# Sink transposes in other score banks, halves of a low part, later weight quarters, and logits fetched by DMA in a fused attention and two-MoE kernel

**Profiler page.** How to read it: one execution, slowest core, us unless ns; L and a number is a source line. 1 busy time by engine, 2 the same in 40 slices (tenths; PEclk the granted TensorE clock), 3 DMA queues, 4 the chain that set the end, 5 groups by cost and what they waited for, 6 DMA issues and landing times.

```text
span 616.1 us, 13243 instructions
## 1 busy us (share of the span) xinstructions
PE 600.3 (97%) x4717; PEld 507.4 (82%) x4717; DVE 418.7 (68%) x1332; ACT 290.6 (47%) x692; POOL 321.8 (52%) x281
## 2 busy tenths in 40 slices
PE   8999999999999999999999999999999999999995
PEld 6676679989899899989987887777777889888894
DVE  4667662333246619999898998888956767667670
ACT  5999993333323333332332224243336755567540
POOL 8666762554465546555456652000085876667741
PEclk9999999999999999999999999999999999999999
DMA  9323373333554364454214151412569578876500
GB/s 288 104 81 121 116 271 100 104 103 103 184 159 127 114 207 136 128 184 135 70 36 143 53 189 47 155 52 68 205 237 381 195 223 283 298 254 251 173 27 26
DMA packets 76096, 94.36 MB, mean 153 GB/s; under 512 B 4448, under 2 KB 53888, under 8 KB 75392
## 3 DMA queue, kind: packets, MB, share of 16 engines
q1 hardware_dynamic: 73696, 86.82, 43.1%
q0 software_dynamic: 2048, 6.29, 3.2%
q10 hardware_dynamic: 288, 0.41, 0.2%
HBM read 87.16 MB, written 6.34 MB: 152 GB/s over the span
## 4 chain that ended last, share of the span: by engine, by line
PE 86%; DVE 7%; issue 3%; ACT 2%; DMA 0%; POOL 0%; DVEq 0%; ACTq 0%; POOLq 0%
PE bank L1293 14%; PE bank L1295 13%; PE bank L1294 13%; PE bank L1420 13%; PE bank L1521 8%; PE bank L1544 4%; PE bank L1523 4%; PE bank L1280 3%; PE bank L1214 2%; PE bank L1306 2%; PE bank L1230 2%; PE bank L1371 1%; ACT pe_sb L684 1%; PE bank L1462 1%; PE bank L1503 1%
## 5 line engine op out<-in xcount | busy, mean ns | idle before, releaser
L541 POOL TENSOR_TENSOR wl_ab<-raw_ab,wh_ab 128x1024 fp32r<-128x1024 f32 x46 | 110.1, 2394 | 109.5 <-ACT wh_ab L656 109.5
L1293 PE MATMUL bank<-xh,wh_ab 128*128 128x384 f32 x384 | 131.7, 343 | 0.0
L1295 PE MATMUL bank<-xh,wl_ab 128*128 128x384 f32 x384 | 128.7, 335 | 0.0
L1294 PE MATMUL bank<-xl,wh_ab 128*128 128x384 f32 x384 | 128.6, 335 | 0.0
L612 POOL TENSOR_TENSOR w2l<-w_raw,w2h 128x1024 fp32r<-128x1024 f32 x32 | 75.7, 2393 | 36.9 <-DVE w1l L1099 36.7
L670 ACT ACTIVATE hid<-bank 128x384 f32<-128x384 f32 x48 | 23.6, 491 | 145.9 <-PE bank L1295 145.9
L1293 PEld LDWEIGHTS bank<-xh,wh_ab 128*128 128x128 f32 x384 | 72.0, 188 | 8.0 <-issue 6.2
L986 DVE TENSOR_TENSOR hid<-hid,bank 128x384 f32<-128x384 f32 x48 | 26.6, 554 | 75.2 <-ACT hid L670 75.2
L1521 PE MATMUL bank<-xg,w1h 128*128 128x384 f32 x256 | 73.7, 359 | 1.6 <-issue 1.4
L1294 PEld LDWEIGHTS bank<-xl,wh_ab 128*128 128x128 f32 x384 | 72.1, 188 | 0.0
L1295 PEld LDWEIGHTS bank<-xh,wl_ab 128*128 128x128 f32 x384 | 72.1, 188 | 0.0
(11 more groups left out here) (166 smaller groups left out, 1240.5 us busy)
## 6 DMA issues: line engine op xcount, KB each, us to landing
w_sb<-in_moe_w_dram SPq DMA_DIRECT2D x8, 2048.0 KB, 9.2
w_raw<-in_moe_w_dram SPq DMA_DIRECT2D x32, 512.0 KB, 7.5
raw_ab<-in_moe_w_a_dram SPq DMA_DIRECT2D x48, 256.0 KB, 3.0
raw_ab<-in_moe_w_b_dram SPq DMA_DIRECT2D x48, 256.0 KB, 3.5
raw_out<-in_moe_w_out_dram SPq DMA_DIRECT2D x24, 256.0 KB, 2.7
lb<-logit_rows SPq DMA_DIRECT2D x4, 1536.0 KB, 6.5
v_sb<-in_v_dram SPq DMA_DIRECT2D x8, 384.0 KB
woT<-in_moe_w_outT_dram SPq DMA_DIRECT2D x1, 3072.0 KB, 11.4
```

The costliest lines, as they stand in the source:

```text
L541: pool.tensor_tensor(wl_ab[s % 2][:, :], raw_ab[s % 3][:, :], wh_ab[s % 2][:, :].bitcast(F32), ALU.subtract).then_inc(abl_done, 1)
L1293: pe.matmul(dst, lh, rh, start=first, stop=False)
L1294: pe.matmul(dst, lh, rl, start=False, stop=False)
L1295: return pe.matmul(dst, ll, rh, start=False, stop=last)
```

**Timings so far.**

| what | value |
|---|---|
| median of 3 runs | 618.13 us |
| profiled execution, time / span | 617.87 us / 616.1 us |
| TensorE matmul busy | 600.3 us (97%) |
| VectorE, GpSimd, ScalarE busy | 418.7, 321.8, 290.6 us |
| granted TensorE clock | 0.999 |
| attention, 0 to 103 us: TensorE, ScalarE busy | 97.58, 84.67 us |
| gated steps, 103 to 318 us: TensorE busy | all of it |
| 465 to 486 us (first to second expert): TensorE busy | 19.62 us |
| broadcast of logits `lb`, issue to landing | 6.5 us, 4 times |
| `wg` load (16 KB in rows of 32 bytes), issue to landing | 3.7 us |
| load of the gated weights `raw_ab`, issue to landing | 3.0 and 3.5 us |

**Reference program.**

```python
scores = scale * q @ k.T; keep = (pos < n_sink) | ((rel >= 0) & (rel < window))
x = softmax(where(keep, scores, -1e9)) @ v        # 2 x 8 heads x 768 x 64 -> 1536 x 512
y = ((x @ w_a) * (x @ w_b)) @ w_out               # 512 -> 1536 -> 512
logits = y @ w_gate                               # 1536 x 8
# tokens go to experts in order of falling logit, at most 192 to an expert
out[mask_e] = relu(y[mask_e] @ w1[e]) @ w2[e]     # 512 -> 1024 -> 512, 8 experts
```

**Modification.** Seven edits. The sink transposes of a quad go to score banks 0 and 1 in place of 1 and 3, and the banks of the gated products are renumbered to fit. The low part of a gated step is made in two halves, each counted by a semaphore; the first 12 products wait for one half, the other 12 for both. ScalarE makes the high part for step s+2 ahead of its copy of product a. The third and fourth quarter of `w2` of expert 1 are split after `w1` of expert 1. The logits of chunks 0 to 2 reach `L` by three DMAs each, of 128x8 elements, from DRAM; TensorE turns only those of the last chunk. VectorE waits for its own sums where they were waited for through TensorE before.

```diff
+    def lows(s):
+        return PIECES * min(s, 2) + 2 * max(0, s - 2)
...
-        SINKS = [SB_[i][0:2 * n_sink, MID:MID + P] for i in (1, 3)]
+        SINKS = [SB_[i][0:2 * n_sink, MID:MID + P] for i in (0, 1)]
-        AB_, BB_, LT_, LG, LATE = banks[0:2], banks[2:4], banks[4:6], banks[6], banks[7]
+        AB_, BB_ = (banks[2], banks[0]), (banks[3], banks[1])
...
# SyncE, spread_logits(c)
+                if c < NC - 1:
+                    for t in range(TC):
+                        sp.dma_start(L[:, TC * c + t, :],
+                                     l_dram.rearrange("(c x) b -> c (x b)", c=NC)[c, :].rearrange(
+                                         "(e t p) -> t p e", e=E, t=TC)[t], allow_slow_non_contiguous=True).then_inc(l_in[c], 16)
...
# GpSimd, low_ab(s)
-                pool.tensor_tensor(wl_ab[s % 2][:, :], raw_ab[s % 3][:, :], wh_ab[s % 2][:, :].bitcast(F32),
-                                   ALU.subtract).then_inc(abl_done, 1)
+                for at in (slice(0, KD * P), slice(KD * P, 2 * KD * P)):
+                    pool.tensor_tensor(wl_ab[s % 2][:, at], raw_ab[s % 3][:, at], wh_ab[s % 2][:, at].bitcast(F32),
+                                       ALU.subtract).then_inc(abl_done, 1)
...
# ScalarE, h_part(s)
-                act.activation(hid[:, f, C * c:C * (c + 1)], AB_[s % 2][:, 0:C], ACT.Copy).then_inc(a_out, 1)
                 if s + 2 < STEPS:
                     split_ab(s + 2)
+                act.activation(hid[:, f, C * c:C * (c + 1)], AB_[s % 2][:, 0:C], ACT.Copy).then_inc(a_out, 1)
...
# ScalarE, experts
-                    if e == 0 and f >= KF - 4:
-                        high_w2(1, f - (KF - 4))
+                    if e == 0 and f >= KF - 2:
+                        high_w2(1, f - (KF - 2))
...
                     for kk in range(KD):
                         high_w1(e + 1, kk)
+                if e == 0:
+                    high_w2(1, 2)
+                    high_w2(1, 3)
...
# VectorE, compare_of_step
-                    dve.wait_ge(l_out, c)
+                    dve.wait_ge(l_in[c - 1], 16 * TC)
-            if s % NF == 2 and s > NF:
-                l_copy(s // NF - 1)
...
# TensorE
-                if u % 2 == 1:
+                if u % 4 < 2:
                     pe.wait_ge(sinkT_out, sinks_before(max(0, u // 4 - 2)))
-                    pe.wait_ge(s_masked, min(4 * (q + 2) + 2 * a + 2, UNITS))
+                    pe.wait_ge(s_masked, min(4 * (q + 2) + a + 1, UNITS))
-                    pe.wait_ge(abl_done, splits(s + 1))
+                    pe.wait_ge(abl_done, (lows(s) + lows(s + 1)) // 2)
-                if n == 1:
+                else:
+                    pe.wait_ge(abl_done, lows(s + 1))
                     count_groups(s - 2)
...
-                if f == 1 and c > 0:
-                    logits(c - 1)
```

More of the change, by code:

```diff
@@ L323, in build @@
         lb_in = [sem(f"lb_in{c}") for c in range(NC)]
+        l_in = [sem(f"l_in{c}") for c in range(NC - 1)]
         routed = sem("routed")
@@ L344, in build @@
         SB_, PT_, OB_ = banks[0:4], banks[4:6], banks[6:8]
-        SINKS = [SB_[i][0:2 * n_sink, MID:MID + P] for i in (1, 3)]
-        AB_, BB_, LT_, LG, LATE = banks[0:2], banks[2:4], banks[4:6], banks[6], banks[7]
+        SINKS = [SB_[i][0:2 * n_sink, MID:MID + P] for i in (0, 1)]
+        AB_, BB_ = (banks[2], banks[0]), (banks[3], banks[1])
+        LT_, LG, LATE = banks[4:6], banks[6], banks[7]
         LATER = LATE[:, P:P + C]
         OWN, WOG = LG[:, P:P + C], LG[:, 0:NF * E]
-        YB_ = [banks[i] for i in (0, 2, 1, 3, 5, 4)]
+        YB_ = [banks[i] for i in (2, 3, 0, 1, 5, 4)]
         CNT, POS = banks[6], banks[6]
@@ L383, in load_ab @@
                 if s >= 3:
-                    sp.wait_ge(abl_done, splits(s - 2))
+                    sp.wait_ge(abl_done, lows(s - 2))
                 for n, w in enumerate((w_a, w_b)):
@@ L399, in load_w1 @@
                     sp.wait_ge(ab_ready, STEPS)
-                    sp.wait_ge(abl_done, splits(STEPS))
+                    sp.wait_ge(abl_done, lows(STEPS))
                 if e >= 2:
@@ L654, in split_ab @@
                 act.wait_ge(ab_ready, s - 1)
-                act.wait_ge(abl_done, splits(s - 1))
+                act.wait_ge(abl_done, lows(s - 1))
                 act.activation(wh_ab[s % 2][:, :], raw_ab[s % 3][:, :], ACT.Copy).then_inc(abh_done, 1)
@@ L718, in LS_copy @@
                 act.wait_ge(ls_ready, 1)
-                act.wait_ge(l_ready, c)
                 act.wait_ge(l_stored, 16 * c)
@@ L903, in gate_sums @@
                 dve.tensor_tensor(gate_sum, gate_half[0:E, :], gate_half[TILE:TILE + E, :], ALU.add).then_inc(gate_summed, 1)
+                dve.wait_ge(gate_summed, i + 1)
             def logit_sums(c):
@@ L910, in logit_sums @@
                 if c >= 1:
-                    dve.wait_ge(l_ready, c)
                     dve.wait_ge(l_stored, 16 * c)
                 dve.tensor_tensor(LS_sb[:, :], LT_half[0:E, :], LT_half[TILE:TILE + E, :], ALU.add).then_inc(ls_out, 1)
+                dve.wait_ge(ls_out, c + 1)
             def l_copy(c):
-                dve.wait_ge(l_ready, c + 1)
+                dve.wait_ge(l_ready, 1)
                 dve.tensor_copy(L[:, TC * c:TC * (c + 1), :],
@@ L970, in compare_of_step @@
                     dve.wait_ge(lb_in[c - 1], 16)
-                    dve.wait_ge(l_out, c)
-                if s == 3 * NF + 2 and k == 0:
-                    dve.wait_ge(l_ready, c)
+                    dve.wait_ge(l_in[c - 1], 16 * TC)
                 for unit in here[k:k + 1] if k < 2 else here[2:]:
@@ L1014, in _ @@
             l_copy(NC - 1)
-            dve.wait_ge(l_out, NC)
+            dve.wait_ge(l_out, 1)
             n = 0
@@ L1384, in logits @@
                 pe.wait_ge(ls_out, c + 1)
[L1385 to L1392, removed]
+                pe.wait_ge(row_summed, ROWS)
                 for t in range(TC):
```

**Effect.** Change in run time: -1.0%.

The changed kernel takes 611.76 us (median of 4 runs, 611.67 to 612.05); the kernel before took 618.25 us beside it (median of 4, 617.83 to 618.47). The ratio is 0.9897 with a 95% interval of 0.9879 to 0.9914: 6.5 us faster. 612.7 us was forecast, range 609.5 to 616.5.

The account below looks back on a forecast made before the run. TensorE was taken to bound the kernel, 600.3 us busy of 616.1. Gains of 2.2 + 0.9 + 1.4 + 1.4 = 5.9 us, less 0.5 us for the DMAs, gave 612.7 us, range 609.5 to 616.5 us.

Parts of the forecast that it names:

- Attention: Second sink transpose's wait for the fourth unit's mask goes (6.6 us on the weight load); part reappears elsewhere, 2.2 us counted.
- Low part of the gated weights: Gated steps: the split 0.4 us earlier and the half-sized wait remove 0.9 us of visible TensorE waits.
- The later copy of product a has a step of room: Gated steps: ScalarE's copy of product a, moved later, has a step of room; no cost counted.
- Logits by DMA: Three turns of logits leave TensorE, each 0.28 us plus a next product longer by 0.2 us: 1.4 us gained.
- The nine DMAs of 1024 four-byte elements: Queued ahead of the gated weights; three should cost 2 to 5 us of queue, about the triple buffer's room; 0.5 us deducted.
- the losing case: About 60 ns per DMA element: 11.5 us per three, weights 6 us late after each of three chunks, about 630 us.
- Between the first two experts: With w1 ahead of a quarter of w2 on ScalarE, TensorE's idle 0.75 and 0.64 us on w1 go: 1.4 us.

**Why the prediction was right, and where a step of it failed.**

The change makes the kernel 6.5 us faster (618.25 to 611.76 us). The main cause is in attention: TensorE no longer waits for the masks of later units before it turns the sinks. With the old mask waits alone put back the kernel took 616.33 us, 4.57 us more; with the sink part alone on the old kernel it took 613.64 us, 4.46 us less than the 618.10 us beside it. These two agree with the 4.43 us by which attention ends earlier in the trace.

**Attention, forecast 2.2 us, measured 4.4 to 4.6 us.** The forecast saw 6.6 us of waits for masks on the weight load and kept a third of it, on the ground that ScalarE is busy 84.67 of 103 us and would become the next link. The mechanism was right, and this discount was too large. (The two sink transposes now wait for a mask one unit and two units earlier; the forecast says two.) All waits for masks ahead of the sink transposes went, 6.6 us of the weight load and 2.8 us of the matmuls, which are in part the same time. Part did turn up elsewhere, as forecast: ahead of the products with the values the weight load stands idle 3.8 us, 17 times, in place of 0.9 us, 4 times, with no releaser shown. But TensorE's matmuls got no new wait in attention, and ScalarE did not become the next link. In the chain of waits over the first 103 us of the kernel before, 12.0% was "issue" and 7.8% the exponentials of ScalarE; in the changed kernel they are 3.1% and 3.8%, and with the old waits put back 12.2% and 7.8%. A reading that fits, argued and not tried by itself: the wait stood in the middle of TensorE's queue and delayed what stands behind it, the scores of the next quad too, and with them the exponentials, so that ScalarE's lateness was in part the effect of the wait.

**Low part of the gated weights, forecast 0.9 us, measured about 1.1 us in two chunks.** A chunk of twelve steps takes 52.22 us after and 53.25 us before; 0.48 us of the difference are the logits, and the other 0.55 us, in each of the chunks 1 and 2, are put down to waits for the low part that are gone (0.9 us in the whole trace before); that is what is left over, as no run undid this part alone. The forecast gave the credit to two edits together, the earlier split and the half-sized wait. With the copy of product a first and the halves kept, a chunk takes the same 52.22 us; with every product waiting for both halves besides, it takes 53.64 us and the kernel 2.81 us more. So the halves are enough by themselves in these chunks, and the split did not have to go ahead of the copy. Whether the earlier split would be enough without the halves was not run.

**"The later copy of product a has a step of room": this step failed.** The forecast let ScalarE copy product a after the split at no cost, as TensorE's banks are double buffered, and in most steps TensorE indeed does not wait. But a bank comes free only through VectorE, whose product of a and b starts after the copy, and VectorE in chunk 2 has 4.21 us of work a step against TensorE's 4.16 us and works without a gap from its first ranking unit on. The 1.06 us by which the split delays that start are carried through the chunk (the product that opens VectorE's unbroken run starts at 225.53 us, with the copy first at 224.47 us). At the next chunk TensorE stood 1.38 us waiting for VectorE's product. With the copy put back ahead of the split the wait was 0.26 us and the kernel took 610.64 us: this part of the change costs about 1.1 us, and the rest without it is 7.5 us faster than the kernel before (610.64 against 618.10 us beside it).

**Logits by DMA, forecast 1.4 us, measured 1.1 us.** With three chunks' logits turned on TensorE again the kernel took 612.86 us, 1.10 us more. Two of three turns cost 0.5 us each as forecast; the third costs nothing because it falls where TensorE waits for VectorE.

**The nine DMAs of 1024 four-byte elements, forecast to cost 0.5 us and in the worst case 18 us.** No cost is visible: TensorE waits for no weights. The profile's rows of the queue that SyncE feeds give the price of an element. It was busy 43.1% of 616.1 us before and 44.6% of 609.9 us after, on 16 DMA engines: 103.6 us of engine time more, for 9360 packets more, about 11 ns each (an estimate; the rounding of the shares alone allows 10 to 12). The 192 packets that three DMAs put on an engine then take 2.1 us, at the low end of the 2 to 5 us forecast and far from the 11.5 us of the losing case. The Trainium skill, DMA: Bandwidth & Descriptors, section Bandwidth, reads about 10.5 ns a packet out of the floor of its smallest transfers, which GpSimd issued; this trace agrees for DMAs issued from SyncE. What the forecast left out is that issuing the three holds SyncE's queue for 5.7 to 6.7 us, so that after chunk 0 the next load of weights leaves at 166.53 us, against 163.20 us in the kernel that turns the logits on TensorE. As TensorE waits for no weights, the triple buffer takes this up.

**Between the first two experts, forecast 1.4 us, measured 0.9 us.** ScalarE starts w1 right behind `xg`, and one of the two waits of TensorE went. The other, 0.64 us, stayed in the changed kernel, and this is why the forecast was too high: VectorE works without a gap from 463.82 us to the end of the last quarter of w1's low part at 470.76 us, and TensorE goes on at 470.87 us. One quarter in that run took 2.76 us where the others took 1.21 us; the 1.55 us are more than the 0.64 us of the wait (see the last section). With the old order of w2 and w1 put back the kernel took 612.96 us, 1.20 us more, of which 0.9 us lie at this place.

Summed, the parts are 4.5 us for the sinks, 1.1 for the logits and 1.2 for the order of w2 and w1, each from a run, and 1.1 us for the low part, from the traces, less 1.1 us for the later copy, from a run: 6.8 us against 6.5 measured. The kernel before took 618.25, 618.10 and 617.90 us in the three series of runs, so a rest of 0.3 us says nothing. That the forecast of 5.4 us came near is in part luck. Attention was put 2.3 us and the low part 0.2 us too low, and the DMAs were charged 0.5 us that does not show; against that stand the 1.1 us of the later copy, which it put at nothing, 0.3 us by which the logits were put too high, and 0.2 to 0.5 us at the first two experts.

**What to carry to other kernels.**

The sums of idle time do not price a wait in the middle of a queue: here they were 2.8 us on the matmuls and 6.6 us on the weight load, and removing the wait gave 4.4 us. Before discounting such a gain because another engine is nearly as busy, ask whether that engine is late by itself or only because it is fed late. Before moving one operation ahead of another on an engine off the critical path, look whom the delayed one starts and how much slack that engine has in its fullest stretch, not on average. In this kernel three transfers of 1024 tiny elements after a chunk were cheaper than an interruption of TensorE of 0.5 us, with a queue that had nothing urgent for the 6 to 7 us that their issue took.

**What the runs showed that was not expected.**

With w1 of expert 1 now earlier, one of VectorE's subtractions of its low part met GpSimd's subtraction for w2. Timeline of the changed kernel: GpSimd's two pieces, VectorE's one, then the copies and the last two pieces on VectorE, and the matmul of TensorE that waits for the last of them:

```profile
460.75 4.73 POOL L624 TENSOR_TENSOR w2l<-w_raw,w2h 128x1024 fp32r<-128x1024 f32 x2
...
463.82 2.76 DVE L1110 TENSOR_TENSOR w1l<-w_sb,w1h 128x1024 fp32r<-128x1024 f32 x1 [0.58 <-ACT w1h L756]
...
467.63 0.86 DVE L1181 COPY o_sb<-bank 64x256 f32<-64x256 f32 x2
468.42 2.34 DVE L1110 TENSOR_TENSOR w1l<-w_sb,w1h 128x1024 fp32r<-128x1024 f32 x2
...
470.87 0.41 PE L1524 MATMUL bank<-xg,w1h 128*128 128x384 f32 x1 [0.64 <-issue]
```

VectorE's piece took 2.76 us; the other three pieces of that expert took about 1.21 us, with GpSimd idle beside them. GpSimd ended at 465.48 us, VectorE's piece 1.10 us later, about the time of one undisturbed piece. The Trainium skill, SBUF — State Buffer, section Who interferes with whom, says that a VectorE instruction with two inputs in SBUF and a GpSimd instruction that reads SBUF exclude each other, and the second to issue waits until the first is done; this row agrees. The same shows in every trace. In the five kernels that make w1 ahead of the last quarters of w2 the first two pieces take 3.88 or 3.89 us together; in the three with the old order, where GpSimd has ended before VectorE starts, they take 2.36 us. It is probably not free: VectorE works without a gap from this piece on, the values that it copies at 467.63 us were there at 463.71 us, and TensorE's 0.64 us end 0.1 us after the last piece. With a first piece 1.55 us shorter that wait should be gone. No run held GpSimd back, so both the exclusion as the cause and its price of up to 0.64 us are argued, not shown by an experiment.

The issue of a DMA of 1024 four-byte elements held SyncE's queue for 1.5 us in the median of nine and 5.0 us at most, where a load of the same kernel with rows of 512 bytes held it for 0.4 to 0.5 us.
